# Row steps placed one by one, weights split in place, and a separate first chunk in a three-stage kernel

### What does this kernel compute?

```python
# q, k, v, a_re, a_im: (4, 8, 768, 48)
mag = np.sqrt(a_re * a_re + a_im * a_im)
scale = np.minimum(mag, 0.999) / (mag + 1e-06)
a_re_n, a_im_n = a_re * scale, a_im * scale
for t in range(S):
    new_re = ar * S_re - ai * S_im            # ar, ai: a_re_n, a_im_n at t
    new_im = ar * S_im + ai * S_re
    S_re, S_im = new_re + k_t v_t^T, new_im
    y[:, :, t] = q_t S_re
x = y as (3072, 384)
x = (relu(x @ w_in) ** 2) @ w_out             # 384 -> 2048 -> 384
xn = x / rms(x) * rms_g
out = (silu(xn @ w_gate) * (xn @ w_val)) @ w_out2   # 384 -> 1536 -> 384
```

### What does the change do?

- The row steps, seven per unit before, are cut into eight on ScalarE and eleven on VectorE, and each engine has its own table of places, in quarters of a slot; chunks 1 and 2 have tables of their own, and the attention groups stand in other slots. The decay is written to t instead of a.
- The passes ahead of the loop are replaced by an explicit order. The first unit of rows comes before the second, the values of the first two batches are loaded before the rows, and the weights are split while the first MLP's pass runs: its slots wait for the pieces that they need.
- w_in and w_out are loaded into the places of their own low parts and split there, instead of through the three staging tiles. The order of the pieces is by halves of columns.
- Queries are stored to DRAM as soon as they are made, with semaphores apart from those of the keys; values are loaded first.
- In the first chunk the groups alternate between two sets of PSUM banks, and x is split straight from PSUM. In later chunks only the last batch's x is.
- In the first chunk a group's scores wait for the masks of the group before the last, not of the last.
- The diff below leaves out the cut of the row steps into named ones, ScalarE's order of the first chunk (it follows VectorE's), and the renamed calls.

```diff
-    st_1, e = put("st_1", [P, J * TB], F32, w_end)
-    st_2, e = put("st_2", [P, J * TB], F32, e)
-    assert e == at[0]
+
+    wi_in, _ = put("wi_in", [P, J, N1 * P], F32, w_in_at + 4 * J * N1 * P)
+    wo_in, _ = put("wo_in", [P, N1, M], F32, w_out_at + 4 * N1 * M)
...
+    def banks(n, g):
+
+        return (2, 3, 4) if isinstance(n, int) and n == 0 and g % 2 else (ps_s, ps_k, ps_y)
+
+    def turn_bank(n):
+
+        return 1 if isinstance(n, int) and n == 0 else ps_s
+
+    def ahead(n, gi):
+
+        return gi - 1 if isinstance(n, int) and n == 0 else gi
...
+    in_1, out_1 = pieces(w_in, wi_hi, wi_lo, 1, 1024, wi_in), pieces(w_out, wo_hi, wo_lo, 4, M, wo_in)
+    first = in_1[:J] + out_1[:2] + in_1[J:] + out_1[2:]
...
+    def arrived(i):
+
+        return (w_in_1[i], 16) if i < N_FIRST else (w_staged[(i - N_FIRST) % 2], 16 * ((i - N_FIRST) // 2) + 16)
 
     def load_piece(sp, i):
-        before = i - 3 if i < N_FIRST else i - 2 if i >= N_FIRST + 2 else -1
-        if before >= 0:
-
-            sp.wait_ge(w_lo, before + 1)
-        sp.dma_start(staged(i), (first + second + third)[i][0]).then_inc(w_staged[staging(i)[1]], 16)
+        if i >= N_FIRST + 2:
+
+            sp.wait_ge(w_lo, i - 1)
+        sp.dma_start(staged(i), (first + second + third)[i][0]).then_inc(arrived(i)[0], 16)
...
-    STEPS = [{0: 6, 1: 7, 2: 8, 3: 9, 4: 10, 5: 11, 6: 12},
-             {0: 14, 1: 15, 2: 16, 3: 17, 4: 18, 5: 19, 6: 20}]
-
-    FIRST_STEPS = [{0: 0, 1: 1, 2: 2, 3: 3, 4: 4, 5: 5, 6: 6},
-                   {0: 1, 1: 3, 2: 4, 3: 5, 4: 6, 5: 7, 6: 8}]
-    SECOND_STEPS = [{0: 2, 1: 3, 2: 4, 3: 5, 4: 6, 5: 7, 6: 8},
-                    {0: 9, 1: 10, 2: 16, 3: 17, 4: 18, 5: 19, 6: 20}]
-    FIRST_SLOTS = 1 + max(at_ for steps in FIRST_STEPS for at_ in steps.values())
-    SK_ = [2, 3, 4, 5, 10, 11, 12, 13]
-    XT_ = [6, 8, 14, 15]
-
-    SK_0 = [0, 1, 2, 3, 4, 5, 6, 7]
-    XT_0 = [2, 4, 6, 8]
-
-    def plan(n):
-
-        if isinstance(n, int) and n == 0:
-            return SK_0, XT_0, XT_0[-1]
-        return SK_, XT_, N1 - 1
-
-    def unit_steps(j, n, chunks):
+    ACT_AT = [{"square": 5.5, "logs": 6.5, "inverse": 7.5, "damp": 7.5, "step": 8, "angle": 9, "sine": 11.25, "seed": 11.5},
+              {"square": 12.5, "logs": 13.5, "inverse": 13.5, "damp": 14.5, "step": 15.5, "angle": 15.5, "sine": 19.5, "seed": 20.25}]
+    DVE_AT = [{"add": 5.5, "ratio": 7.5, "log": 7.5, "decay": 8.25, "check": 9.5, "phase": 9.5, "turn": 10.5, "query": 11.5, "rows_q": 11.5, "invert": 11.5, "rows_k": 12.5},
+              {"add": 12.5, "ratio": 13.5, "log": 14.5, "decay": 15.5, "check": 15.5, "phase": 15.5, "turn": 18, "query": 19, "rows_q": 19.5, "invert": 20.5, "rows_k": 20.5}]
+    ACT_AT_1 = [{"sine": 16, "seed": 16.25},
+                {"square": 18, "logs": 18, "inverse": 18.25, "damp": 19, "step": 20.25, "angle": 21.25, "sine": 23, "seed": 23.25}]
+    DVE_AT_1 = [{"query": 16, "rows_q": 16, "invert": 16, "rows_k": 17},
+                {"add": 17.25, "ratio": 18, "log": 19, "decay": 20, "check": 20.5, "phase": 21.5, "turn": 22, "query": 22, "rows_q": 23, "invert": 23.5, "rows_k": 23.5}]
+    ACT_AT_2 = [{"square": 8, "logs": 9.5, "inverse": 9.5, "damp": 11.25, "step": 11.5, "angle": 12.25, "sine": 13.5, "seed": 14.25},
+                {"square": 15, "logs": 15.5, "inverse": 15.5, "damp": 15.5, "step": 17.25, "angle": 18.25, "sine": 20.5, "seed": 20.5}]
+    DVE_AT_2 = [{"add": 7.5, "ratio": 11, "log": 11, "decay": 11.5, "check": 12, "phase": 12.5, "turn": 13, "query": 13, "rows_q": 13.5, "invert": 13.5, "rows_k": 14.5},
+                {"add": 15.25, "ratio": 15.5, "log": 15.5, "decay": 17.25, "check": 17.5, "phase": 18, "turn": 19, "query": 19, "rows_q": 20.5, "invert": 20.5, "rows_k": 22.25}]
+
+    SK = [1, 3, 4, 7, 10, 11, 12, 13]
+    SK_1 = [5, 7, 8, 9, 10, 11, 12, 13]
+    SK_2 = [4, 5, 6, 7, 10, 11, 12, 13]
+    XT, XT_1, XT_2 = ([slots[GB * b + GB - 1] + 2 for b in range(B)] for slots in (SK, SK_1, SK_2))
...
+    FIRST_AT = {1: 4, 2: 5, 5: 6, 6: 7, 8: 8, 10: 9}
...
-    def store_rows(sp, n, u):
-        sp_wait(sp, rows_ready, U * n + u + 1)
+    def ring_read(sp, n, u):
 
         for b in range(UB):
             sp_wait(sp, ring_in[b], 80 * (U * n - U + u + 1))
+
+    def store_queries(sp, n, u):
+        sp_wait(sp, queries_ready, U * n + u + 1)
+        ring_read(sp, n, u)
         for b in range(UB * u, UB * u + UB):
             tiles = slice(b % UB * J, b % UB * J + J)
-            sp.dma_start(q_scr[b].rearrange("p j c x -> p (j c x)"), qst[:, tiles].rearrange("p j c x -> p (j c x)")).then_inc(rows_out[b], 16)
+            sp.dma_start(q_scr[b].rearrange("p j c x -> p (j c x)"), qst[:, tiles].rearrange("p j c x -> p (j c x)")).then_inc(q_out[b], 16)
+
+    def store_keys(sp, n, u):
+        sp_wait(sp, rows_ready, U * n + u + 1)
+        for b in range(UB * u, UB * u + UB):
             sp.dma_start(k_scr[b].rearrange("c p j t -> p c (j t)"),
-                         m[u][:].rearrange("p c (b x) -> p b c x", b=UB)[:, b % UB]).then_inc(rows_out[b], 16)
+                         m[u][:].rearrange("p c (b x) -> p b c x", b=UB)[:, b % UB]).then_inc(k_out[b], 16)
+
+    def load_values(sp, n, b):
+
+        sp_wait(sp, state_ready, NG * n + GB * (b - 1))
+        sp.dma_start(vring[:, b % 2], v_rows[n, b]).then_inc(ring_in[b % 2], 16)
 
     def load_ring(sp, n, b):
-        u, s = b // UB, b % 2
-        sp_wait(sp, rows_out[b], 32 * n + 32)
-
-        sp_wait(sp, state_ready, NG * n + GB * (b - 1))
+        s = b % 2
+        sp_wait(sp, q_out[b], 16 * n + 16)
         qr = q_scr[b].rearrange("p j c x -> (p j) c x").rearrange("(h d) c x -> c d h x", d=D)
         for c in range(2):
-            to = slice(c * D, c * D + D)
-            sp.dma_start(qring[to, s], qr[c]).then_inc(ring_in[s], 16)
+            sp.dma_start(qring[c * D:c * D + D, s], qr[c]).then_inc(ring_in[s], 16)
+        sp_wait(sp, k_out[b], 16 * n + 16)
+        for c in range(2):
             kr = k_scr[b, c].rearrange("p j t -> (p j) t").rearrange("(h d) t -> d h t", d=D)
-            sp.dma_start(kring[to, s], kr).then_inc(ring_in[s], 16)
-        sp.dma_start(vring[:, s], v_rows[n, b]).then_inc(ring_in[s], 16)
+            sp.dma_start(kring[c * D:c * D + D, s], kr).then_inc(ring_in[s], 16)
 
     def sp_half(sp, n, u, more):
 
-        store_rows(sp, n, u)
+        store_queries(sp, n, u)
+        store_keys(sp, n, u)
         if more:
             load_a(sp, n + 1, u)
         if u == 0:
             load_qk(sp, n, 1, U * n + 1)
         elif more:
             load_qk(sp, n + 1, 0, U * n + 2)
-        load_ring(sp, n, UB * u)
-        load_ring(sp, n, UB * u + 1)
+        for b in range(UB * u, UB * u + UB):
+            load_values(sp, n, b)
+            load_ring(sp, n, b)
...
-        for i in range(0, 6):
+        for i in range(4):
             load_piece(sp, i)
-        store_rows(sp, 0, 0)
+        load_values(sp, 0, 0)
+        load_values(sp, 0, 1)
+        store_queries(sp, 0, 0)
+        store_keys(sp, 0, 0)
         load_ring(sp, 0, 0)
         load_ring(sp, 0, 1)
-        load_piece(sp, 6)
         load_a(sp, 1, 0)
         load_qk(sp, 1, 0, 1)
-        store_rows(sp, 0, 1)
+        store_queries(sp, 0, 1)
+        store_keys(sp, 0, 1)
+        load_values(sp, 0, 2)
+        load_ring(sp, 0, 2)
+        load_values(sp, 0, 3)
+        load_ring(sp, 0, 3)
         load_a(sp, 1, 1)
-        for i in range(7, N_FIRST):
+        for i in range(4, N_FIRST):
             load_piece(sp, i)
-        load_ring(sp, 0, 2)
-        load_ring(sp, 0, 3)
         sp_half(sp, 1, 0, True)
...
+    def act_split_x(act, n, b):
+
+        act.wait_ge(xt_ps, B * n + b + 1)
+        act.activation(x_hi[:, :, b * P:(b + 1) * P], ps[:, turn_bank(n), 0:M].rearrange("p (j t) -> p j t", t=P), ACT.Copy).then_inc(x_hi_ready, 1)
+
+    def act_split_xt(act, n):
+
+        act.wait_ge(h_ps, N1 * n)
+        act.activation(x_hi[:, :, 0:TB - P], xt[:, :, 0:TB - P], ACT.Copy).then_inc(x_hi_ready, B - 1)
...
+    def dve_split_xt(dve, n):
+
+        dve.wait_ge(x_hi_ready, B * n + B - 1)
+        to = slice(0, TB - P)
+        dve.tensor_tensor(x_lo[:, :, to], xt[:, :, to], f32(x_hi[:, :, to]), ALU.subtract).then_inc(x_ready, B - 1)
...
-        iteration(-1, False, False, (1,))
-        iteration(0, False, True, (1,))
-        iteration(1, True, True, (0, 1))
-        with dve.Fori(2, CH - 1) as n:
-            iteration(n, True, True, (0, 1))
-        iteration(CH - 1, True, True, (0,))
+        steps(0, 0, "add", "ratio", "log")
+        steps(0, 1, "add")
+        steps(0, 0, "decay", "check", "phase", "turn", "query", "rows_q", "invert", "rows_k")
+        steps(0, 1, "ratio", "log", "decay", "check", "phase", "turn")
+        dve_mask(dve, 0, 0)
+        steps(0, 1, "query", "rows_q")
+        dve_mask(dve, 0, 1)
+        dve_state(dve, 0, 0)
+        steps(0, 1, "invert", "rows_k")
+        dve_mask(dve, 0, 2)
+        dve_state(dve, 0, 1)
```

(232 more changed lines are left out.)

153 lines of the change are left out of this document (81 added, 72 removed).

### What does the profiler show before the change?

The page is one execution under the profiler, slowest core; times in us unless marked ns, Lnnn a source line. Parts: engine busy times, 40 slices in busy tenths (PEclk is TensorE's granted clock), DMA queues, the critical chain, the costliest instruction groups (busy, mean ns, idle before and its releaser), DMA issues.

```text
span 1223.2 us, 15697 instructions
## 1 busy us (share of the span) xinstructions
PE 1111.5 (91%) x5878; PEld 970.7 (79%) x5878; DVE 536.2 (44%) x869; ACT 575.4 (47%) x847; POOL 1.2 (0%) x11
## 2 busy tenths in 40 slices
PE   0277969999998999999899999999999999999997
PEld 0277968878787887879788887888888888888886
DVE  6826564654647465554632343433322232232221
ACT  7425446474746647474733565523334233342312
POOL 0000000000000000000000000000000000000000
PEclk9958789898999989899999999999999999999998
DMA  4591336253360606254150223201010010100000
GB/s 172 128 288 33 111 58 169 71 124 116 53 168 26 168 36 157 74 94 122 46 139 4 78 78 94 62 1 53 1 51 0 0 51 0 52 0 0 26 1 27
DMA packets 66999, 89.65 MB, mean 73 GB/s; under 512 B 4241, under 2 KB 56977, under 8 KB 66961
## 3 DMA queue, kind: packets, MB, share of 16 engines
q1 hardware_dynamic: 66960, 89.18, 27.2%
HBM read 60.70 MB, written 28.46 MB: 73 GB/s over the span
## 4 chain that ended last, share of the span: by engine, by line
PE 75%; DVE 8%; ACT 7%; ACTq 3%; DMA 3%; issue 2%; DVEq 1%; SPq 1%
PE ps L907 46%; PE ps L1014 12%; PE ps L927 4%; PE ps L944 4%; PE ps L943 3%; PE ps L947 3%; DVE m L721 2%; DMA xt<-in_moe_w_out 1%; PE ps L929 1%; ACT m L481 1%; ACTq L543 1%; ACTq L480 1%; DVE act_lo L786 1%; DMA vring<-in_v_rows 1%; DVE t L728 1%
## 5 line engine op out<-in xcount | busy, mean ns | idle before, releaser
L817 DVE TENSOR_TENSOR act_b<-act_a,ps 128x512 f32<-128x512 f32 x72 | 49.5, 687 | 263.0 <-ACT act_a L598 262.8
L598 ACT ACTIVATE act_a<-ps 128x512 f32<-128x512 f32 x72 | 43.1, 598 | 243.3 <-PE ps L907 243.3
L786 DVE TENSOR_TENSOR act_lo<-act_b,act_hi 128x512 fp32r<-128x512 f32 x96 | 66.3, 691 | 177.0 <-ACT act_hi L551 175.2
L907 PE MATMUL ps<-act_hi,wo_hi 128*128 128x512 f32 x288 | 120.6, 419 | 4.6 <-DVE act_lo L786 4.6
L907 PE MATMUL ps<-x_hi,wi_hi 128*128 128x512 f32 x288 | 115.0, 399 | 1.2 <-ACT act_a L542 1.2
L907 PE MATMUL ps<-act_lo,wo_hi 128*128 128x512 f32 x288 | 114.4, 397 | 0.0
L907 PE MATMUL ps<-act_hi,wo_lo 128*128 128x512 f32 x288 | 114.1, 396 | 0.0
L907 PE MATMUL ps<-x_lo,wi_hi 128*128 128x512 f32 x288 | 113.7, 395 | 0.0
L907 PE MATMUL ps<-x_hi,wi_lo 128*128 128x512 f32 x288 | 113.6, 394 | 0.0
L542 ACT ACTIVATE act_a<-ps 128x512 f32<-128x512 f32 x96 | 56.8, 592 | 110.6 <-PE ps L907 110.6
L1014 PE MATMUL ps<-w_hi,act_lo 128*128 128x384 f32 x288 | 97.0, 337 | 0.0
(11 more groups left out here) (141 smaller groups left out, 2096.6 us busy)
## 6 DMA issues: line engine op xcount, KB each, us to landing
q_scr<-qst SPq DMA_DIRECT2D x24, 390.0 KB, 3.7
qring<-q_scr SPq DMA_DIRECT2D x48, 195.0 KB, 6.1
a<-in_a_rows SPq DMA_DIRECT2D x12, 768.0 KB, 5.9
qk<-in_qk_rows SPq DMA_DIRECT2D x12, 768.0 KB, 8.0
k_scr<-m SPq DMA_DIRECT2D x24, 384.0 KB, 4.1
kring<-k_scr SPq DMA_DIRECT2D x48, 192.0 KB, 6.3
vring<-in_v_rows SPq DMA_DIRECT2D x24, 192.0 KB, 6.6
x_dram<-xt SPq DMA_DIRECT2D x6, 768.0 KB, 3.3
```

The costliest lines, as they stand in the source:

```text
L598: act.activation(act_a[:], ps[:, ps_g + j % 2], ACT.Silu).then_inc(silu_done, 1)
L786: dve.tensor_tensor(act_lo[:, j % 2], act_b[:, j % 2], f32(act_hi[:, j % 2]), ALU.subtract).then_inc(g_ready, 1)
L817: dve.tensor_tensor(act_b[:, j % 2], act_a[:], ps[:, ps_v + j % 2], ALU.mult).then_inc(gated, 1)
L907: done = pe.matmul(out_ap, w_, x_, start=flags[0] and i == 0, stop=flags[1] and i == n - 1)
```

### What were the times without the change?

| what | us |
|---|---|
| median of 3 timed runs | 1227.29 |
| lowest, highest | 1221.08, 1227.31 |
| the profiled execution's own time | 1224.93 |
| its span | 1223.2 |
| PE busy in the span | 1111.5 (91%) |
| ACT busy | 575.4 (47%) |
| DVE busy | 536.2 (44%) |

### What was predicted before the run?

TensorE was taken to set the time, busy 434.3 of 458 us from 162 to 620 us. About 50 us at the start plus 8 in the loop gave 1227 - 58 = 1169 us, range 1142 to 1200.

### What happened to the run time?

Faster: a run takes 7.6% less time than it did.

| | before | after |
|---|---|---|
| median of the timed runs, us | 1224.18 | 1129.37 |
| lowest, highest | 1214.59, 1227.31 | 1128.45, 1129.90 |
| span of the profiled execution | 1223.2 | 1126.7 |

The ratio is 0.924, with a 95% interval of 0.918 to 0.929: 95 us less.

A forecast was written before the change was run, and what follows sets the result against it.

The forecast's parts named there:

- the start: Before the first MLP: TensorE would begin that MLP near 98 instead of 139 us, a gain of 41 us.
- the loop's term: In the loop, where TensorE idles 23.7 us, 19.8 of it waiting for masks: better placement should save perhaps 8 us.
- The estimate of 14 us for the first unit's rows: First chunk: rows some 14 us earlier, because VectorE and ScalarE no longer weave in the second unit and three weight pieces.
- a term of 9 to 14 us: First chunk's attention: the other groups, with two sets of banks, take an estimated 40 to 45 us instead of 54.
- The stall of 16.7 us: First chunk: TensorE stalls behind a weight piece's load that VectorE's order puts ahead of a mask; all 16.7 us would go.
- the ring wait of 9.4 us: Between 139 and 162 us TensorE waits 9.4 us for the next chunk's ring; this would go, its first group in slot 5.
- The way to the other side: First MLP's pass: added work makes VectorE fall behind, TensorE stalls at clock 0.69, about 1235 us; chance of slower 0.03.

### Why was the prediction too timid: a third of the loop's gaps, and nothing for the clock behind them?

- **The main cause of the outcome.** The kernel took 1129 us and not the 1169 of the forecast. Of the 96.5 us between the spans before and after, 50.1 were won ahead of the first MLP, 2.4 in the loop's first pass, which holds it, and 44.4 in passes 2 to 5, the others that hold attention. There the gain was 36 us over what was forecast, nearly the whole miss: one long row step on VectorE stood ahead of a mask that TensorE needs, and the gaps that it made on TensorE also brought its clock down. The direction was forecast rightly and the start nearly so; the loop was not.
- **The step that failed: the loop's term.** It put 8 us on "finer placing", out of 23.7 us of idle time in the loop. Passes 2 to 5 gained 44.4. Two errors lie in it. First, it took most of the idle time for something that would stay, with nothing read to say so. In fact most of it hung on one item: VectorE ran the phase's scan and the turn as one block of 5.8 us ahead of a mask, and this made seven gaps, 15.8 of the 21.6 us idle in passes 2 to 5. With this step alone cut in two in the kernel before, and it and the steps behind it one slot later, passes 2 to 5 fell from 430.3 to 393.2 us and the kernel from 1223.1 to 1182.8. With the old slots of row steps and attention groups put back in the kernel after, the gaps came back and it took 1164.4 instead of 1129.4 us.
- **The second error in the same step: the clock was read as a level and not as a consequence.** The sum named a clock of 0.94 in the loop and gave it no term. With the one step cut in two, 15.8 us of gaps went, the clock rose from 0.95 to 1.00, and the same matmuls took 388.25 instead of 408.40 us, another 20.2 us. Behind a gap of 2.47 us the granted clock was at 0.52, and a matmul of 128x512 took 0.63 instead of 0.39 us. So one microsecond of these gaps cost more than one further microsecond in slow matmuls. The Trainium skill says the same of the mechanism ("TensorE: Matmul & The Clock Gate", section "What's actually happening"): the clock is gated to 1.2 GHz after idling and comes back to 2.4 GHz with sustained work. The two levels are what the trace shows, with the granted clock falling to 0.5 in the stretch behind the gaps.
- **Why VectorE held TensorE up while only half busy.** In passes 2 to 5 of the kernel before, VectorE was busy for 224.7 of 430 us, and the share alone says that it has time to spare. But an engine does its work in its order: the mask's scores were in PSUM at 377.0 and the mask ran at 384.3, behind a row step that TensorE did not need yet. The Trainium skill has this in "PSUM — Partial Sum Buffer", section "Engine vs sequencer instructions": the queues of ScalarE and VectorE are strict FIFO. The trace agrees: here VectorE ran step, split and mask in the order of the code.
- **The start, forecast as 41 us and measured as 50.1.** The first MLP was expected at 98 and came at 94.2. The other 5 us are an error of reading: the forecast took 139 us, the end of the first chunk's attention, for the start of the MLP, whose first matmul stood at 144.3. The estimate of 14 us for the first unit's rows was good (49.3 to 33.2 us, 16), and the first attention, expected near 46, began at 43.2. Two sets of banks were part of a term of 9 to 14 us; without the second set in the kernel after, the first MLP started 7.4 us later.
- **The stall of 16.7 us was read too simply.** That is how long the load of the weight piece stood on the chain of waits. TensorE itself was idle for 6.5 us in one wait there, and not behind a mask of VectorE but behind ScalarE: its split of that piece at 81.2 us stood ahead of the copy that TensorE needed, at 82.6. In the kernel before, with the pieces loaded in place and a third ring ahead of the last ones, the time from the first group's matmuls to the third group's of the first chunk fell from 24.1 to 11.3 us: 12.8 instead of 16.7.
- **What the start's gain is made of.** Undone one at a time in the kernel after, the first MLP started later by 16.0 us with all weights split ahead of it, by 8.5 with the two units' rows woven, and by 7.4 with one set of banks. These make 32 of the 50 us and need not add up. In the kernel before, weights in place and a third ring ahead of the last pieces brought the first MLP forward by 22.2 us, the largest share that a single run shows; it overlaps with the others. The staging tiles tied ring loads, weight loads and splits into one order, so that a free TensorE waited on a weight piece.
- **The term that came out smaller: the ring wait of 9.4 us in the first pass.** The wait did shrink, from 9.4 to 1.7 us, and a wait of 2.0 us for a mask went too, but the pass got only 2.4 us shorter, 116.1 to 113.7. TensorE now waits there for 6.8 us on splits of the hidden values. The longest of these waits, 4.3 us, stands behind row steps on both engines: ScalarE's, from 99.5 to 104.3 us, come ahead of the ReLU, and VectorE's, until 107.4, ahead of the split. The way to the other side that the prediction named was VectorE falling behind in this pass. VectorE is indeed busy for 83.6 instead of 62.7 us in it, but with the weight splits moved out of the pass it was busy for 73.2, and the wait for hidden values was still 6.0 us; so the splits are not what took the gain. How the rest divides is open, also because the pass took 118.1 us with the same code in another run. That way's 1235 us does not follow from its terms either: a pass of 90 us at a clock of 0.69 instead of 1 costs 40 us, which gives 1209, and its further stalls had no number.
- **What stays open.** The last 18 of the start's 50 us were not taken apart (values ahead of the rows, queries stored ahead of keys, the order of the pieces). And the 7 us by which the full change beats the single cut in passes 2 to 5 were not divided between the tables, the groups' slots and the split of x from PSUM. Why the clock falls behind one short gap and not behind another was not found.

### What carries over to other kernels?

Before forecasting what a new placement is worth, list the bottleneck engine's gaps and look at what stood ahead of the releaser in its queue. Gaps that recur at one place per pass can be one item, as here, and cutting it may be worth more than retuning everything. Then price the gap with its clock: compare the mean of one matmul behind it with one elsewhere, and add what the slow ones cost. And do not count on a pass getting shorter because work is taken out of it: look first whether what the pass waits for stands behind that work.

### What did the runs show of the hardware?

- In a stream that was otherwise nearly without a break, each of seven gaps of 2.0 to 2.5 us on TensorE was followed by a stretch at the low clock (0.95 over passes 2 to 5). With the mask gaps gone but one gap of 1.15 us and one of 0.3 us left in each pass, the clock stayed at 1.00. The price of the long ones was larger than the gaps: 20.2 us of slow matmuls on 15.8 us.
- Whether a short gap is followed by the low clock differed between executions of the same code. In the pass of the first MLP, a gap of 0.83 us was not followed by it in the kernel after. In the kernel with the loop's old slots, whose code for that pass is the same, a gap of 0.69 us at the same place was followed by some 7 us at a clock of 0.5. The pass took 113.7 and 118.1 us.
- DMA engines that were full (302 GB/s, busy share 1.04) let TensorE stay busy for 90% of the time when the transfers that it needed stood ahead of the last weight pieces, where at 327 GB/s in another order it had 68%.
